# Forty-five products of several shapes and types added behind TensorE's final product

## What was changed

After the last step of the last piece TensorE issues 45 further products into bank 7, which nothing reads afterwards. They read `hi_sb` as the stationary operand and `w_hi` as the moving one, both float32r except in the last two groups, which read the same bytes as float32. A group sets the number of stationary columns (128, 127, 112 or 96), the number of moving columns (256, 512 or 128) and the number of rows contracted (128 or 127). The wait in front of them is for the 144th relu, which empties bank 7 for the last time. No other engine's code is changed, and none waits for the new products.

```diff
@@ -2038,6 +2038,24 @@
             steps(HALVES - 2, 0, False, False, False)
             steps(HALVES - 1, 1, False, False, True)
 
+            pe.wait_ge(r_ready, F2C + KP * HALVES)
+
+            def row_of(times, toks, cols, reals=128, dtype=F32R):
+                for x in range(times):
+                    pe.matmul(bank[7][0:toks, 0:cols], hi_sb[0:reals, x % 2, 0:toks].bitcast(dtype), w_hi[0:reals, x, 0:cols].bitcast(dtype),
+                              start=True, stop=True, skip_group_check=True)
+
+            row_of(5, P, PAIR)
+            row_of(5, P - 1, PAIR)
+            row_of(5, P - QUAD // 2, PAIR)
+            row_of(4, P - QUAD, PAIR)
+            row_of(4, P, BANK)
+            row_of(4, P - 1, BANK)
+            row_of(5, P, P)
+            row_of(5, P, PAIR, P - 1)
+            row_of(4, P, P, P, F32)
+            row_of(4, P - 1, P, P, F32)
+
```

## The computation

```python
# attention: keys and values are means over 8 positions (72 keys), softmax, times values
scores = scale * np.matmul(q, k_p.transpose(0, 1, 3, 2))
attn = softmax(scores);  attn_out = np.matmul(attn, v_p)
x = attn_out.transpose(0, 2, 1, 3).reshape(4608, 512)
# soft mixture: 8 experts with 4 slots each
logits = x @ phi
slot_input = softmax(logits, 0).T @ x
slot_out[e] = np.maximum(slot_input[e] @ w1[e], 0.0) @ w2[e]
x = softmax(logits, 1) @ slot_out
# squared relu layer, 512 -> 2048 -> 512
r = np.maximum(x @ w_in, 0.0)
return (s * (r * r) + b) @ w_out
```

## Baseline

| | |
|---|---|
| time, median of 3 runs | 646.07 us (645.42 to 647.38) |
| span of the profiled execution | 650.3 us |
| TensorE matmul busy | 629.7 us (97%), 6462 instructions |
| TensorE weight load busy | 547.8 us (84%) |
| VectorE / ScalarE / GpSimd busy | 481.5 / 448.9 / 124.2 us |
| mean granted TensorE clock | 0.986 of full speed |
| chain that ended last, share of TensorE | 89% |
| last layer's output stores | 36 of 256 KB, median 2.3 us from issue to landing |

### Its profile

The page is one execution under the profiler, slowest core; times in us unless marked ns, Lnnn a source line. Parts: engine busy times, 40 slices in busy tenths (PEclk is TensorE's granted clock), DMA queues, the critical chain, the costliest instruction groups (busy, mean ns, idle before and its releaser), DMA issues.

```text
span 650.3 us, 16686 instructions
## 1 busy us (share of the span) xinstructions
PE 629.7 (97%) x6462; PEld 547.8 (84%) x6462; DVE 481.5 (74%) x796; ACT 448.9 (69%) x754; POOL 124.2 (19%) x126
## 2 busy tenths in 40 slices
PE   7799999999999999999999999999999999999996
PEld 7676776776763347889999999999999999999996
DVE  4888665665535739886888878888888887888876
ACT  1588766676522169996777777777777777777772
POOL 3787887542210010004000000000000000000001
PEclk9699989999999999999999999999999999999999
DMA  9968879386459980001000000000000000000001
GB/s 330 321 196 328 331 236 404 77 329 250 158 206 411 414 366 1 1 1 42 26 34 18 34 16 32 16 32 16 32 16 30 18 32 16 16 32 16 33 18 66
DMA packets 26005, 80.50 MB, mean 124 GB/s; under 512 B 6496, under 2 KB 14688, under 8 KB 23392
## 3 DMA queue, kind: packets, MB, share of 16 engines
q1 hardware_dynamic: 25952, 79.76, 32.9%
HBM read 70.32 MB, written 9.44 MB: 123 GB/s over the span
## 4 chain that ended last, share of the span: by engine, by line
PE 89%; DVE 3%; DMA 2%; POOL 2%; issue 2%; ACT 1%; DVEq 0%; ACTq 0%; POOLq 0%
PE bank L1999 16%; PE bank L2010 16%; PE bank L2000 16%; PE bank L1904 5%; PE bank L1772 5%; PE bank L1725 2%; PE bank L1751 2%; PE bank L1927 2%; PE bank L1631 2%; PE bank L1934 2%; PE bank L1930 2%; PE bank L1864 2%; PE bank L1840 2%; PE bank L1663 2%; DMA kvbuf<-in_v_dram 2%
## 5 line engine op out<-in xcount | busy, mean ns | idle before, releaser
L1388 DVE TENSOR_TENSOR lo_sb<-a_sb,hi_sb 128x896 fp32r<-128x896 f32 x128 | 140.1, 1094 | 57.2 <-PE bank L2010 55.5
L1053 ACT ACTIVATE hi_sb<-a_sb 128x896 fp32r<-128x896 f32 x128 | 122.2, 955 | 77.1 <-PE bank L2000 74.8
L1999 PE MATMUL bank<-w_hi,hi_sb 128*128 128x256 f32 x381 | 96.9, 283 | 0.0
L2000 PE MATMUL bank<-w_lo,hi_sb 128*128 128x256 f32 x381 | 96.9, 283 | 0.0
L1038 ACT ACTIVATE a_sb<-r_sb 128x512 f32<-128x512 f32 x144 | 91.1, 632 | 6.4
L2010 PE MATMUL bank<-w_hi,lo_sb 128*128 128x256 f32 x381 | 87.1, 283 | 0.0
L1031 ACT ACTIVATE r_sb<-bank 128x512 f32<-128x512 f32 x144 | 83.6, 580 | 0.1
L1999 PEld LDWEIGHTS bank<-w_hi,hi_sb 128*128 128x128 f32 x381 | 73.2, 192 | 0.0
L2000 PEld LDWEIGHTS bank<-w_lo,hi_sb 128*128 128x128 f32 x381 | 73.2, 192 | 0.0
L864 POOL TENSOR_TENSOR pu_sb<-pu_sb,logits 128x256 f32<-128x256 f32 x1 | 0.7, 740 | 334.5 <-DVE x_sb L1446 334.5
L1999 PE MATMUL bank<-t_early,hi_sb 128*128 128x256 f32 x256 | 64.3, 283 | 0.0
(11 more groups left out here) (213 smaller groups left out, 1333.0 us busy)
## 6 DMA issues: line engine op xcount, KB each, us to landing
early_third<-in_moe_w_dram SPq DMA_DIRECT2D x5, 2048.0 KB, 11.5
kvbuf<-in_k_dram SPq DMA_DIRECT2D x12, 768.0 KB, 5.6
kvbuf<-in_v_dram SPq DMA_DIRECT2D x12, 768.0 KB, 6.1
out_dram<-o_sb SPq DMA_DIRECT2D x36, 256.0 KB, 2.3
qbuf<-in_q_dram SPq DMA_DIRECT2D x8, 1024.0 KB, 7.9
early<-in_moe_w_dram SPq DMA_DIRECT2D x4, 2048.0 KB, 9.9
late<-in_moe_w_dram SPq DMA_DIRECT2D x3, 2048.0 KB, 14.3
after_last<-in_moe_w_dram SPq DMA_DIRECT2D x2, 2048.0 KB, 8.2
```

The source lines that it names most:

```text
L1053: act.activation(hi_sb[:, n % 2, :], a_sb[:, n % ARING, P:2 * CH], ACT.Copy).then_inc(hi_ready, 1)
L1388: dve.tensor_tensor(lo_sb[:, n % 2, :], a_sb[:, n % ARING, P:2 * CH], hi_sb[:, n % 2, :].bitcast(F32), ALU.subtract).then_inc(lo_ready, 1)
L1999: pe.matmul(acc, hi, rhs_hi, start=(k == 0 and (at == AT1 or at % 2 == 1)), stop=False, skip_group_check=True)
L2000: last = pe.matmul(acc, hi, rhs_lo, start=False, stop=False, skip_group_check=True)
```

## Timing with the edit

About level: a run takes 0.32% more time than it did.

The changed kernel takes 648.41 us (median of 18 runs, 647.02 to 650.47) against 646.11 us (median of 18, 644.75 to 649.98). The ratio is 1.0032, with a 95% interval of 1.0019 to 1.0044: 2.1 us slower, between 1.2 and 2.8, a third of a per cent.

The account below looks back on a forecast made before the run. TensorE, with 5.4 us of slack, would take over the end from the last store: 7.7 to 9 us of products end 2.5 to 3.8 us behind the old end, plus 0.4 closing; 3.5 us more expected, 649.6 us, range 647.9 to 651.2.

Parts of the forecast that it names:

- its 3.5 us: Whole kernel: expected slowdown from the 45 products added on TensorE at the end; slower was given 0.86.
- TensorE has about 5.4 us of slack: Kernel's end: TensorE could start its next product at 644.90 us, about 5.4 us before the 650.3 us span ends.
- None of it delays the joins: Last joins: they do not read bank 7 and the 144th relu is long past, so no delay.
- The 45 products take 7.7 us in sum: Added block on TensorE: 2.3, 0.6, 1.8, 2.0 and 1.0 us by shape, 7.7 us together.
- Narrower stationary operands may load slower: Added block: narrower or 127-row stationary operands might cost up to 0.04 us more each, bringing the sum to 9 us.
- 0.4 us of closing follows TensorE: Kernel's end: about 0.4 us follows TensorE's last product, as a store's landing at 649.6 to 649.9 stands before 650.3.
- the stated way to the other side: Added block: lowest prices, 128-column float32r at 0.07 us, closing hidden; only 1.5 us slower, 647.5 us; same was given 0.12.

Follow-up runs that it names:

- first table of shapes: Changed kernel with 21 groups of 12 products of other shapes in place of its 45 products; one look at distances between starts, no timed ratio.
- second table: Changed kernel with nine groups of 12 float32r products, each behind 12 of 128 stationary and 256 moving columns, in place of its 45; one look, no timed ratio.

## Looking back

### Why the forecast of slower held, and why its 3.5 us was too much

**The main cause.** TensorE had nothing to do for the last 5.3 us of the kernel before, while the last joins (the sums that VectorE and GpSimd write to the output tiles), the last two stores and the closing (each engine's final semaphore instructions) ran: its last product ended at 645.06 us, the span at 650.35. The added block takes 7.03 us there, and 0.25 us of closing follows. So the tail grew from 5.29 to 7.28 us, by 1.99 us, and the measured time by 2.1 us (ratio 1.0032, 1.0019 to 1.0044). About 5 of the 7 us are hidden, the rest is paid in full. The old tail itself was 5.09 to 5.31 us in the four traces in which a store sets the end, with the landing of the last store, so a pair of traces gives the growth only to within 0.2 us.

Point by point:

- *TensorE has about 5.4 us of slack from where its next product could start (5.29 from the end of its last), and the stores set the old end.* Right. Without its last two stores the kernel before had a tail of 2.61 us instead of 5.29; the changed kernel without them kept its 7.28 us. With 24 of the added products, 2.85 us long, the tail was 5.09 us, not longer than before. With the block twice it was 14.30 us in two traces, 9.0 us more; the second block cost its full 7.03 us. With the block ahead of the last step instead, where nothing hides it, the kernel was slower by 7.6 us (ratio 1.0117, 1.0087 to 1.0147).
- *None of it delays the joins.* Right: the stores' issues begin 2.06 us after the last real product's start, against 2.05 before, with TensorE busy all that time.
- *The 45 products take 7.7 us in sum.* Too high by 0.7: it was 7.03. The products of 256 columns (2.3 forecast, 2.24 measured), those with 127 contracted rows (0.6, 0.64) and those of 512 columns (1.8, 1.86) were well read from the rows of before. The term most off was the one with no row behind it: five float32r products of 128 moving columns, put at 0.2 us each, took 0.51 us in all. In rows of twelve a product with 128 stationary columns cost 0.11 us whether it moved 192, 128, 64 or 32 columns, and one with 64 stationary and 128 moving columns 0.060: the load of the stationary columns sets the price. The float32 ones took 1.78 us instead of 2.0, since their instructions of 128 columns stand 0.11 us apart, not 0.13. The price was the mean of the three distances in a group of four, (0.66 - 0.28) / 3; by the single starts in the trace of before these are 0.165, 0.109 and 0.110 us, the first one late.
- *Narrower stationary operands may load slower, up to 0.04 us each.* They don't. Of the forecast 3.5 us, 2.8 were the sum and the closing, and 0.7 stood for this allowance. At 127, 112 and 96 stationary columns the starts are 0.121, 0.115 and 0.116 us apart against 0.120 at 128, since the load of so many columns (0.112 us for 128) is no longer than the 0.12 us that 256 columns take to move.
- *0.4 us of closing follows TensorE.* It is 0.25 us behind TensorE's last product. The 0.4 us was read behind the landing of a store, put at 649.6 to 649.9 us; the landing was at 649.82, and 0.53 us lay between it and the end. So the length of the closing depends on what ends last: it was 0.53 us behind VectorE's last add too, with the last two stores left out.

So the forecast of 3.5 us stood 1.5 us above the 1.99 of the tail: 0.67 for the sum, 0.7 for the allowance and 0.15 for the closing. The mechanism was right, and the direction followed from it, as the forecast sum and closing passed the slack by 2.8 us, more than all these terms together. The size was held only by the width of the range: 648.41 us lies nearer to the 647.5 us of the stated way to the other side (lowest prices, closing hidden) than to the 649.6 forecast, though neither of that way's two reasons came true: a product of 128 columns costs 0.11 us, not 0.07, and the closing shows in full.

What stays open: the time to the start of the last layer was between 233.6 and 240.4 us in the twelve profiles, and all but about 0.2 us of the scatter of their spans, each kernel's own tail aside, stands there. It goes with how long TensorE's granted clock stood at 0.50 in the opening, 6.8 us in the earliest and 17.1 in the latest, but which of the two brings the other is not shown. The kernel with the block twice was once measured 12.1 us slower (10.4 to 13.8) and once 8.6 us (7.1 to 10.2), with the same tail.

### What to carry to other kernels

Work on TensorE behind its last needed result was free up to the length of the tail that the other engines run after it, and cost its full length beyond, as long as it delayed none of them; look for the same on other engines. Read both lengths from the end of the last real instruction; don't compare two spans whose early parts scatter by more than the effect. Price a float32r product as the longer of its moving columns and the load of its stationary ones: here 0.112 us for 128 stationary float32r columns, so that cutting the moving columns from 256 to 128 saves 0.01 us.

### What the runs showed of the hardware beyond that

- A float32 instruction of 256 moving columns, two of which make a product, took 0.216 us, one of 128 columns 0.112 with 128 stationary columns and 0.109 with 64, and one of 64 columns 0.112 with 128 stationary and 0.058 with 64. With 64 stationary columns 128 moving ones take 0.109 us where float32r takes 0.060, about half the rate; with 128 stationary and 64 moving ones both stand at the same floor, 0.112.
- TensorE's granted clock fell to 0.50, its 1.2 GHz level, at about 648.6 us in the first table of shapes and came back at about 652.0, though the profile shows TensorE busy all the while. Before the fall, from 643.0 us on, stood products of 128 stationary columns with 192, 128, 64 and 32 moving ones, 0.11 us apart, and the first few of 64 stationary; before the rise, products of 128, 64 and 256 moving columns at the low clock. With 256-column groups between the groups of other shapes the clock stayed at 1.00. At the low level a product with 127 stationary and 256 moving columns took 0.213 us against 0.120. One with 64 stationary columns took 0.107 us with 64 moving columns as with 128, against 0.058 and 0.060: that fits a load of the stationary columns that slows down with the clock as well, though another floor of the low level is not ruled out.
- Single distances between starts mislead where the shape changes. In the second table the second product of 128 stationary and 64 moving columns starts 0.03 us behind the first, not 0.112, and the second of the 256-column group behind it 0.20 us, not 0.120; the two groups together take 2.77 us, as 24 products at their steady prices do (2.78).
